# Two of six key tiles of the transposed probabilities kept whole and multiplied in FP32

**Trace summary.** The page is one execution under the profiler, slowest core; times in us unless marked ns, Lnnn a source line. Parts: engine busy times, 40 slices in busy tenths (PEclk is TensorE's granted clock), DMA queues, the critical chain, the costliest instruction groups (busy, mean ns, idle before and its releaser), DMA issues.

```text
span 1062.4 us, 12990 instructions
## 1 busy us (share of the span) xinstructions
PE 1021.9 (96%) x4976; PEld 862.6 (81%) x4976; DVE 493.2 (46%) x789; ACT 391.6 (37%) x726; POOL 463.1 (44%) x437
## 2 busy tenths in 40 slices
PE   1899999999999999999999999999999999999998
PEld 0688888888988888888888888888888888888887
DVE  2899999999422222222222222222275334243342
ACT  1688888888320311202022030210225315052240
POOL 0578888886110153351523516234115417054250
PEclk9999999999999999999999999999999999999999
DMA  2844444440230001111011110111101201101002
GB/s 59 223 121 128 127 110 115 120 115 13 99 130 10 27 13 40 40 40 40 0 40 40 40 40 2 38 40 41 40 2 39 80 1 40 40 1 40 1 21 99
DMA packets 27859, 59.94 MB, mean 56 GB/s; under 512 B 3734, under 2 KB 5910, under 8 KB 27670
## 3 DMA queue, kind: packets, MB, share of 16 engines
q1 hardware_dynamic: 27798, 59.11, 18.8%
HBM read 38.24 MB, written 3.17 MB: 39 GB/s over the span
## 4 chain that ended last, share of the span: by engine, by line
PE 76%; DVE 17%; DMA 3%; issue 1%; ACT 1%; POOL 1%; SPq 0%; ACTq 0%
PE psum L442 74%; DVE row_negmax L650 6%; DVE probsT_lo L663 6%; DMA probs<-in_qT 2%; DVE qm_ops L639 1%; DVE attn_raw L672 1%; DVE row_inverse L581 1%; DMA k_ops<-kq_raw 1%; PE psum L511 1%; DMA kq_raw<-in_qT 1%; DVE row_weight L658 1%; ACT probs L786 0%; POOL kq_raw L863 0%; PE psum L498 0%; DVE row_inverse L583 0%
## 5 line engine op out<-in xcount | busy, mean ns | idle before, releaser
L442 PE MATMUL psum<-x_hi,w_hi 128*128 128x512 f32 (+1 forms) x592 | 227.1, 384 | 0.0
L442 PE MATMUL psum<-x_hi,w_lo 128*128 128x512 f32 (+1 forms) x592 | 226.9, 383 | 0.0
L442 PE MATMUL psum<-x_lo,w_hi 128*128 128x512 f32 (+1 forms) x592 | 226.9, 383 | 0.0
L845 POOL TENSOR_TENSOR w_lo<-w_raw,w_hi 128x512 fp32r<-128x512 f32 x96 | 123.1, 1288 | 221.7 <-ACT w_hi L755 221.7
L825 ACT ACTIVATE h_hi<-psum 128x512 fp32r<-128x512 f32 (+1 forms) x92 | 54.2, 589 | 390.6 <-PE psum L442 390.6
L688 DVE SCALAR_TENSOR_TENSOR h_lo<-psum,h_hi 128x512 fp32r<-128x512 f32 (+1 forms) x92 | 62.6, 680 | 187.5 <-ACT h_hi L825 187.5
L442 PE MATMUL psum<-h_hi,w_hi 128*128 128x512 f32 x384 | 149.4, 389 | 0.0
L442 PE MATMUL psum<-h_lo,w_hi 128*128 128x512 f32 x384 | 149.4, 389 | 0.0
L442 PE MATMUL psum<-h_hi,w_lo 128*128 128x512 f32 x384 | 149.4, 389 | 0.0
L908 POOL TENSOR_TENSOR acc<-acc,tmp 128x512 f32<-128x512 f32 x72 | 93.2, 1294 | 119.2 <-DVE tmp L708 119.2
L442 PEld LDWEIGHTS psum<-x_hi,w_hi 128*128 128x128 f32 x592 | 111.2, 188 | 21.8
(11 more groups left out here) (75 smaller groups left out, 1483.1 us busy)
## 6 DMA issues: line engine op xcount, KB each, us to landing
w_raw<-in_w SPq DMA_DIRECT2D x16, 1024.0 KB, 5.1
w_raw<-in_w_in SPq DMA_DIRECT2D x4, 1024.0 KB, 5.0
w_raw<-in_w_out SPq DMA_DIRECT2D x4, 1024.0 KB, 5.2
v_raw<-in_v SPq DMA_DIRECT2D x16, 192.0 KB, 2.5
gate<-gate_dram SPq DMA_DIRECT2D x1, 3072.0 KB, 9.5
out<-acc SPq DMA_DIRECT2D x12, 256.0 KB, 2.0
kq_raw<-in_kT SPq DMA_DIRECT2D x15, 192.0 KB, 3.1
kq_raw<-in_qT SPq DMA_DIRECT2D x15, 192.0 KB, 3.4
```

The source lines that it names most:

```text
L442: made = e.matmul(psum[:, bank, 0:width], left, right, start=t == 0 and n == 0, stop=t == MT - 1 and n == 2)
L845: e.tensor_tensor(w_lo[:, u % 2, t, :], w_raw[:, u % 2, t, :], w_hi[:, u % 2, t, :].bitcast(F32), ALU.subtract).then_inc(w_low_done, 1)
```

**Starting point.**

| | before |
|---|---|
| time, median of 3 | 1065.04 us (1065.0 to 1066.66) |
| profiled execution | 1064.21 us, span 1062.4 us |
| PE (TensorE) busy | 1021.9 us, 96% |
| DVE (VectorE) busy | 493.2 us, 46% |
| ACT (ScalarE) busy | 391.6 us, 37% |
| POOL (GpSimd) busy | 463.1 us, 44% |
| chain that ended last | PE 76%, DVE 17%, DMA 3% |
| granted TensorE clock | 0.999 of full speed |

**Task.**

```python
def _attn_ref(q, k, v, proj):              # q, k, v: (2, 8, 768, 64), proj: (64, 6), all float32
    q_bits = (np.einsum('bhsd,dk->bhsk', q, proj) > 0).astype(np.int64)
    k_bits = (np.einsum('bhsd,dk->bhsk', k, proj) > 0).astype(np.int64)
...
    mask = q_bucket[:, :, :, None] == k_bucket[:, :, None, :]
    scores = np.where(mask, scale * np.matmul(q, k.transpose(0, 1, 3, 2)), -1000000000.0)
    scores = scores - np.max(scores, axis=-1, keepdims=True)
    attn = np.exp(scores)
    attn = attn / (np.sum(attn, axis=-1, keepdims=True) + 1e-09)
    return np.matmul(attn, v).astype(np.float32)

def reference(...):
    x = attention output as (1536, 512)
    x = sum over 4 experts of p[:, e] * (relu(x @ w1[e]) @ w2[e])       # 512 -> 1024 -> 512
    h = x @ w_in                                                       # 512 -> 2048
    g = where(h >= 1, h, where(h <= -1, 0, (h + 1)**2 / 4))
    return g @ w_out                                                   # 2048 -> 512
```

**Change tried.** Turns are regrouped: of the three for two query tiles, two hold key tiles 0 to 3 of one query tile each, and the middle one holds key tiles 4 and 5 of both. The first kind is still split in a high and a low part. The middle one is copied once by ScalarE, whole, as float32, and has no subtraction by VectorE. V's key tiles 4 and 5 are loaded by a DMA of their own straight into a float32 operand whose other 64 columns are zero, and each of them takes part in one FP32 product per half head, accumulated in the same PSUM bank, instead of two FP32R products. The load of V stands later in the order (t + 3.4 for t + 2.62), and the last part of an attend waits for the middle turns. The rest of the diff, left out, declares semaphores and shifts the counts of one by the new memset.

```diff
--- before.py
+++ after.py
@@ -35,6 +35,7 @@
     PC = SIDE + MASK_ROWS
     TURN = BANK // P
     PARTS = 3
+    SPLIT_KT = KT - 2
     OPS, PROBS, TMP = 3, 6, 2
     SCORE_SLOTS, TURN_BANK, TURN_BANKS, OUT_BANK = 2, 4, 3, 7
     EARLY_BANKS, BANKS = 4, 8
...
@@ -91,7 +92,7 @@
                 at(t + lag + late, "project", h, half)
                 at(t + then + late, "mask_bits", h, half)
             at(t - 1.54 + late, "mask_rows", h)
-            at(t + 2.62, "load_v", h)
+            at(t + 3.4, "load_v", h)
             at(t + 5.0, "high_v", h)
             at(t + 5.62, "low_v", h)
         at(-10.9, "first_operands", 0)
...
@@ -188,11 +189,14 @@
         km_ops = sb("km_ops", [P, OPS, S], F32R)
         kq_raw = sb("kq_raw", [P, S])
         kq_hi = sb("kq_hi", [P, S], F32R)
-        v_raw = sb("v_raw", [P, KT, D])
-        v_ops = sb("v_ops", [P, 2, KT, 2 * D], F32R)
+        v_raw = sb("v_raw", [P, SPLIT_KT, D])
+        v_ops = sb("v_ops", [P, 2, SPLIT_KT, 2 * D], F32R)
+        v_full = sb("v_full", [P, 2, KT - SPLIT_KT, 2 * D])
         probs = sb("probs", [P, PROBS, S])
-        probsT_hi = sb("probsT_hi", [P, 2, HQ * S], F32R)
-        probsT_lo = sb("probsT_lo", [P, 2, HQ * S], F32R)
+
+        probsT_hi = sb("probsT_hi", [P, 2 * HQ, SPLIT_KT * P], F32R)
+        probsT_lo = sb("probsT_lo", [P, 2 * HQ, SPLIT_KT * P], F32R)
+        probsT_full = sb("probsT_full", [P, 2 * HQ, (KT - SPLIT_KT) * P])
         attn_lowpart = sb("attn_lowpart", [P, HALF])
         attn_raw = sb("attn_raw", [P, S])
         proj_raw = sb("proj_raw", [P, BITS])
...
@@ -306,20 +311,28 @@
         def score_bank(i):
             return 2 * (i % SCORE_SLOTS)
 
+        def turn_blocks(u):
+
+
+            i, n = 2 * (u // 3), u % 3
+            if n == 1:
+                return [(i + a, SPLIT_KT + b) for a in range(2) for b in range(KT - SPLIT_KT)]
+            return [(i + n // 2, kt) for kt in range(SPLIT_KT)]
+
         def turn_of(i):
 
-            return (KT * i + KT - 1) // TURN
+            return 3 * (i // 2) + 1 + i % 2
+
+        def lows(u):
+
+            return 2 * (u // 3) + u % 3 // 2 + 1
 
         def turn_psum(taker):
             return psum[:, turn_bank[taker], :]
 
-        def turned_view(u, tiles):
-            first = TURN * u % (2 * HQ * KT)
-            return tiles[:].rearrange("p a b -> p (a b)")[:, P * first:P * (first + TURN)]
-
         def attend_of(u):
 
-            return (TURN * u + TURN - 1) // (HQ * KT)
+            return turn_blocks(u)[-1][0] // HQ
 
         def x_slice(j):
             tile_pair, half = j // 4, j % 2
...
@@ -341,8 +354,10 @@
         def turn_bank_free(e, taker):
 
             before = bank_before[taker]
-            if before is not None and before[0] == "turn":
-                e.wait_ge(turned_low, before[1][0] + 1)
+            if before is not None and before[0] == "turn" and before[1][0] % 3 == 1:
+                e.wait_ge(turned_high, before[1][0] + 1)
+            elif before is not None and before[0] == "turn":
+                e.wait_ge(turned_low, lows(before[1][0]))
             elif before is not None:
                 e.wait_ge(mask_bits_done, 2 * before[1][0] + before[1][1] + 1)
 
...
@@ -416,7 +431,13 @@
                     h = key[0]
                     if h > 0:
                         e.wait_ge(v_low_done, h)
-                    e.dma_start(v_raw[:], v[h].rearrange("(p t) d -> p t d", t=KT)).then_inc(v_loaded, 16)
+                    source = v[h].rearrange("(p t) d -> p t d", t=KT)
+                    e.dma_start(v_raw[:], source[:, 0:SPLIT_KT, :]).then_inc(v_loaded, 16)
+                    if h == 0:
+                        e.wait_ge(setup_done, 5)
+                    if h >= 2:
+                        e.wait_ge(attended, PARTS * (2 * (h - 2) + 2))
+                    e.dma_start(v_full[:, h % 2, :, 0:D], source[:, SPLIT_KT:KT, :]).then_inc(v_full_loaded[h % 2], 16)
                 elif stage == "load_unit":
                     load_unit(key[0])
             e.wait_ge(attended, 2 * HEADS * PARTS)
...
@@ -490,27 +511,37 @@
                     u = key[0]
                     if u == 0:
                         e.wait_ge(identity_loaded, 16)
-                    e.wait_ge(normed, (TURN * u + TURN - 1) // KT + 1)
+                    e.wait_ge(normed, turn_blocks(u)[-1][0] + 1)
                     turn_bank_free(e, (stage, key))
                     ps = turn_psum((stage, key))
-                    for n in range(TURN):
-                        i, kt = divmod(TURN * u + n, KT)
+                    for n, (i, kt) in enumerate(turn_blocks(u)):
                         made = e.transpose(ps[:, P * n:P * n + P], probs[:, i % PROBS, P * kt:P * kt + P], ident[:])
                     made.then_inc(turned, 1)
                 elif stage == "attend":
                     j, part = key
                     h = j // 2
                     if part == 0:
-                        e.wait_ge(turned_low, turn_of(HQ * j + HQ - 1) + 1)
+                        last_tile = HQ * j + HQ - 1
+                        e.wait_ge(turned_low, lows(3 * (last_tile // 2) + 2 * (last_tile % 2)))
                         if j % 2 == 0:
                             e.wait_ge(v_low_done, h + 1)
                         if j > 0:
                             e.wait_ge(assembled, j)
+                    if part == PARTS - 1:
+                        e.wait_ge(turned_high, 3 * ((HQ * j + HQ - 1) // 2) + 2)
+                        if j % 2 == 0:
+                            e.wait_ge(v_full_loaded[h % 2], 16 * (h // 2 + 1))
+                    tiles = slice(HQ * (j % 2), HQ * (j % 2) + HQ)
+                    sums = psum[:, OUT_BANK, 0:HALF].rearrange("p (a b) -> p a b", a=HQ)
                     for kt in range(KT * part // PARTS, KT * (part + 1) // PARTS):
-                        for n, probsT in enumerate((probsT_hi, probsT_lo)):
-                            made = e.matmul(psum[:, OUT_BANK, 0:HALF].rearrange("p (a b) -> p a b", a=HQ), v_ops[:, h % 2, kt, :],
-                                            probsT[:, j % 2, :].rearrange("p (a b) -> p a b", a=HQ)[:, :, P * kt:P * kt + P],
-                                            start=kt == 0 and n == 0, stop=kt == KT - 1 and n == 1)
+                        if kt < SPLIT_KT:
+                            for n, probsT in enumerate((probsT_hi, probsT_lo)):
+                                made = e.matmul(sums, v_ops[:, h % 2, kt, :], probsT[:, tiles, P * kt:P * kt + P],
+                                                start=kt == 0 and n == 0, stop=False)
+                        else:
+                            n = kt - SPLIT_KT
+                            made = e.matmul(sums, v_full[:, h % 2, n, :], probsT_full[:, tiles, P * n:P * n + P],
+                                            start=False, stop=kt == KT - 1)
                     made.then_inc(attended, 1)
                 elif stage == "early_hidden":
                     k = key[0]
...
@@ -586,6 +617,7 @@
             e.memset(half_col[:], 0.5).then_inc(setup_done, 1)
             e.memset(kq_scale[TOP, :], SCALE).then_inc(setup_done, 1)
             e.memset(kq_scale[BOTTOM, :], 1.0).then_inc(setup_done, 1)
+            e.memset(v_full[:, :, :, D:2 * D], 0.0).then_inc(setup_done, 1)
             for stage, key in ORDER:
                 if stage == "first_operands":
                     half = key[0]
...
@@ -657,10 +689,11 @@
                     e.wait_ge(sums_inverted, 2 * (i // HQ) + 2)
                     e.scalar_tensor_tensor(out=row_weight[:, rows], in0=row_negmax[:, rows], scalar=BIG / 2, in1=row_inverse[:, rows],
                                            op0=ALU.is_lt, op1=ALU.mult).then_inc(weights_done, 1)
-                elif stage == "low_turned":
+                elif stage == "low_turned" and key[0] % 3 != 1:
                     u = key[0]
+                    tile = turn_blocks(u)[0][0] % (2 * HQ)
                     e.wait_ge(turned_high, u + 1)
-                    e.tensor_tensor(turned_view(u, probsT_lo), turn_psum(("turn", key)), turned_view(u, probsT_hi).bitcast(F32),
+                    e.tensor_tensor(probsT_lo[:, tile, :], turn_psum(("turn", key)), probsT_hi[:, tile, :].bitcast(F32),
                                     ALU.subtract).then_inc(turned_low, 1)
                 elif stage == "assemble":
                     j = key[0]
...
@@ -790,7 +823,12 @@
                     e.wait_ge(turned, u + 1)
                     if attend_of(u) >= 2:
                         e.wait_ge(attended, PARTS * (attend_of(u) - 1))
-                    e.activation(turned_view(u, probsT_hi), turn_psum(("turn", key)), ACT.Copy).then_inc(turned_high, 1)
+                    tile = turn_blocks(u)[0][0] % (2 * HQ)
+                    if u % 3 == 1:
+                        made = e.activation(probsT_full[:, tile:tile + 2, :].rearrange("p a b -> p (a b)"), turn_psum(("turn", key)), ACT.Copy)
+                    else:
```

(7 more changed lines are left out.)

**Effect.** The edit cost 0.63% of the run time.

| | before | after |
|---|---|---|
| time, median of 9 runs each | 1064.15 us (1062.7 to 1066.66) | 1069.69 us (1069.09 to 1075.07) |
| ratio, 95% interval | | 1.0063 (1.0046 to 1.008) |
| profiled execution, its span | 1064.21, 1062.4 us | 1075.07, 1073.0 us |

The kernel became slower by 5.5 us between the medians; the ratio of the runs, 1.0063, would be 6.7 us.

A forecast was written before the change was run, and what follows sets the result against it. The prediction took TensorE to set the pace in attention after the change: 1065 us, plus 22 for FP32 products, less 7 of waits given back, made 1080, stated as 1079 us, between 1060 and 1090; slower had chance 0.73.

The forecast's parts named there:

- The two terms that were off: In attention on TensorE: 64 FP32 products adding 22 us, and waits for VectorE giving back 7 us.
- VectorE's freed time: In attention: 48 fewer subtractions free 32 us of VectorE, which turn into idle time because TensorE sets the pace.
- TensorE sets the pace after the change: In attention: with 22 us more work, TensorE sets the pace and VectorE's 32 us become idle time.
- The price of a product: On TensorE in attention: one full FP32 product takes between 0.17 and 0.70 us, taken as 0.70, against 0.35 for a pair.
- The term of 22 us: On TensorE in attention: 64 FP32 products, each 0.35 us more than the pair it replaces, add 22 us.
- The step that failed: On TensorE in attention: waits for VectorE can give back at most 8 us of idle time, 7 counted.
- The other way that the prediction named: On TensorE in attention: FP32 product hardly dearer than the pair, 8 us of idle time gained, about 1057 us; faster: chance 0.2.
- A bound that was not one: VectorE in attention, busy 39.3 of every 40 us: removing 32 us of subtractions lowers this bound by 13%.

**Why the prediction had the direction right and the size wrong.**

The prediction was 1065 + 22 - 7 = 1080 us, given as 1079: TensorE pays for FP32 products, its waits give a little back, VectorE's freed time is worth nothing. The kernel took 1069.69 us against 1064.15, ratio 1.0063 (1.0046 to 1.008): slower, but by 5.5 us instead of some 14. The two terms that were off erred the same way.

**The main cause of the slowdown** is the FP32 products' time on TensorE. With two FP32R passes in the place of each, and all else of the change left in but the later load of V for the second head, the kernel took 1057.16 us, 0.9932 of before; with the FP32 products it took 1068.63 us, 1.0046. They cost the kernel 12 us. The rest of the change is worth a gain of some 7 us. The differences all arise in attention: from the last product with V to the end a profiled execution takes 780.5 us before and 780.7 us with the change.

**TensorE sets the pace after the change: right.** From 80 to 240 us its idle time went from 5.6 us to 0.6 in 160, and the chain that ended last went from 17% VectorE to none. VectorE's freed time is indeed worth next to nothing there: with its third subtraction put back beside the FP32 products the kernel took 1070.29 us for 1068.63.

**The price of a product: somewhat too high.** The prediction bounded a product by four FP32R passes, 0.70 us; it occupies 0.645 us. The term of 22 us measured 18.9 us, and that is 3.5 us of the error.

**The step that failed: that TensorE's waits could give back at most the 8 us of idle time in the rows, of which 7 were counted.** They gave back about 13.6: 18.9 us of added work became 5.3 us of time with V of the second head loaded early. The direct proof is the kernel before with 22.4 us of further FP32R passes and nothing else changed: it took only 8.8 us longer (7.3 to 12 by the interval of the ratio), so its TensorE had 13.6 us to spare with VectorE fully loaded. Two things hid it. First, the 8 us were scaled from the densest stretch; from 40 to 282 us the rows hold 11.4 us of idle time, of which the changed kernel, with V of the second head early, still has 3.2. Second, a busy row runs on after its product has made room for the next (by 0.24 us for four transposes in a row, by 0.17 us for one FP32R product), so a wait up to that length is not seen and a longer one is seen short. That leaves 13.6 - 8.2 = 5.4 us that no idle time showed. An estimate from the starts of TensorE's instructions, over their undisturbed spacing, finds them: 22.7 us of waits in the kernel before, twice its idle time, 8.2 us in the changed kernel with V early, and 9.1 us in the kernel before with the further passes.

**The other way that the prediction named**, a product hardly dearer than the pair and then about 1057 us, came out at that time once its condition was made true: two passes in the place of each FP32 product gave 1057.16 us. That the number fits is in part luck, for the gain was to be TensorE's idle time, and 7.4 of 11.4 us of it stayed.

**A bound that was not one.** VectorE at 98% was taken for a bound that would fall by 13%. With 21.6 us of subtraction taken from the kernel before, and its order left, the time fell by only 2.9 us (ratio 0.9972) and TensorE's idle time stayed at 11.2 us: VectorE then waited for ScalarE's copies (10.3 us, 7.2 before), and the chain that ended last had 4% of VectorE for 17%. So VectorE stood on the chain before, but TensorE with its own waits was close behind. That the fixed order between the engines makes these waits is argued and not shown: no run changed the order alone. With two FP32R passes in the place of each FP32 product, the change gains more than that shrinking did (7.7 against 2.9 us); it takes away a whole instruction and a handoff, where the shrunk one still held its place. Which of these brings the further gain, or whether the regrouped turns do, was not tried.

**The later load of V** was not in the prediction. In the profiled execution V landed 12.3 us after its issue, TensorE stood still for 5.0 us, and its clock was at the lower level after it; loading V of the second head early brings the median from 1069.69 to 1068.63 us, with overlapping intervals, and the late load alone in the kernel before changes nothing (1.0002). So it is 1 us of the medians, 1.8 us by the ratios (1.0063 and 1.0046), and not clear of noise. The three other runs of the changed kernel that took over 1071 us have a mean granted clock of 0.997 or 0.998, as the profiled one has; that they paused too is likely, but they have no trace.

**What to carry to other kernels.**

Measure an engine's slack by the spacing of its starts against the undisturbed spacing, over the whole stage, and not by the idle time between its rows: pipelined rows cover short waits. The full FP32 products here saved subtractions elsewhere but cost nearly as much as four FP32R passes over the same columns (0.645 against 0.70 us). Where two passes make all four products of parts, because both parts of one operand stand side by side, one such product occupies TensorE 1.8 times as long as the pair that it replaces (0.35 us), and its waits may absorb a part of that. A busy share of 98% does not say how far the time will fall when that engine is relieved: try it by shrinking the work with the handoffs left.

**What the runs showed that was not expected.**

- A full FP32 product of 128x384 occupies 0.645 us, less than four FP32R passes as they stand in this kernel (4 x 0.175 = 0.70 us). It stands in the trace as two records, 128 for 64 products.
- TensorE in the kernel before took 22.4 us of further work for 8.8 us of time. Its idle time fell by only 7.8 us, from 11.4 to 3.6.
- After an idle time of 5.0 us TensorE came back at the lower clock level, and two FP32 products took 2.56 us for 1.29.
